# A state product in quarters, a turn and a router in one product, and slots placed a tile sooner, in a retention layer with two expert layers behind it

## The chip, the cores and the metric

One core of a Trainium2 chip runs the whole program. The metric is the device time of one execution in microseconds (us). A core has TensorE for matrix products, VectorE and ScalarE for elementwise work, GpSimd (POOL in the profile) for elementwise work and indirect transfers, SyncE (SP) for issuing transfers, and 16 DMA engines.

## The reference

Three layers follow one another. The first is a linear attention with a decaying state, over 4 batches, 8 heads, 768 positions and 64 dimensions per head. The other two each send every row of 512 numbers to one of 8 experts; they differ in how the gate is made.

```python
for t in range(S):
    state = gamma[None, :, None, None] * state + np.einsum('bhd,bhe->bhde', k[:, :, t], v[:, :, t])
    y[:, :, t] = scale * np.einsum('bhd,bhde->bhe', q[:, :, t], state)
# first expert layer, of x = y as (3072, 512)
logits = x @ w_gate + modality_bias[modality_id]
e_idx = np.argmax(logits, axis=1)      # gate_w: the softmax at e_idx
h = np.maximum(x[mask] @ w1[e], 0.0)
out[mask] = gate_w[mask, None] * (h @ w2[e])
# second expert layer: the same, with a second factor sigmoid(x @ w_output_gate)[e]
```

## The kernel before

**Tiles.** The 768 positions are cut into C = 6 chunks of 128, and with B = 4 batches that makes NT = 24 tiles of 128 rows and 8 heads. Tile t = 4c + b, counted from 0. The heads are taken as four pairs; the two heads of a pair stand in the low and the high 64 of 128 partitions. Within a chunk the attention is a masked product of scores, and a state of 64x64 per head and batch carries what came before.

**TensorE's queue in the attention stage.** In the call of `tile(c, b)` for tile t, TensorE does, in this order: `scores` of t (L412, eight products of 64 rows); `turn_x` of t-2 (L467, four transposes of xT, so that x stands by rows); `route_x` of t-2 (`router`, L456, four products that add up eight logits); `carry_in` of t-1 (L426, the state product: q, scaled by its decay, times the state of the chunk before; not in chunk 0); `attend` of t-1 (L438, scores times v, added to the same y in PSUM, then L449, the update of the state; no update in the last chunk). In the third tile of a chunk `count_chunk` (L496, L497) follows, which counts the rows per expert in the chunk before. y, the sums of the state update, x and the logits each have one PSUM bank. The state of a pair stands as one 128x128 matrix with two filled 64x64 blocks on the diagonal and zeros beside them.

**The others.** VectorE does in `tile(c, b)`: `weigh` (k times its decay, L1063; scores times the mask, L1068, in two halves), `move_state` of t-1 (decay, L1079, then the sum with the update, L1085, one instruction per half of the partitions), `add_bias` of t-2 (L1092, waits for `lg_ready`). Behind this come, once in a chunk, `choose` (the best expert of each row), `weigh_chunk` and `place` (each row's slot in its expert's region of a table in DRAM, L1141). ScalarE copies y to xT (`keep_xT`, L697) and x to x_sb (`keep_x`, L705), and sends it to DRAM. GpSimd scales q (`decay_q`, L871) and scatters the entries of placed rows into the slot table (`place_x`, L882), one indirect transfer per tile. SP loads q, k and v of a tile, 1 MB, as soon as the update of the tile four before has ended (L324).

**The handover.** After chunk 3 is placed, the largest expert so far is chosen (`choose_first`, `first_rows`). SP then loads its first two weight parts (L344), waits until the scatters of chunks 0 to 3 have landed (L380), and reads the first 256 slots (L381). GpSimd gathers their rows (L931), TensorE turns them (L535) and begins the expert products (L562), with the turn and route of tile 23 and the count of chunk 5 in between. All weights are split into a high and a low part (L722, L1175).

The order is written out by hand; semaphores hold the engines together.

## Time and profile before

| what | us |
|---|---|
| median of 3 runs | 899.61 |
| lowest, highest | 897.82, 901.65 |
| the profiled execution | 898.65 |
| its span, first to last instruction | 896.8 |
| TensorE busy in the span | 864.9 |
| GpSimd, VectorE, ScalarE busy | 469.7, 331.9, 314.7 |

The mean granted clock of TensorE over the span is 0.987 of full speed. The attention stage ends at about 130 us of the span; then follow the first expert layer, its routing for the second and the second expert layer. An fp32 product appears in the profile as two passes (two weight loads and two MATMULs), so eight products are sixteen instructions; a transpose is one. Passes that run side by side overlap, and "busy" counts such time once.

### The profile page before, as it was taken

What the parts mean: (1) busy time and instruction counts of PE and PEld (TensorE: products, weight loads), DVE (VectorE), ACT (ScalarE), POOL (GpSimd) and SP (SyncE); (2) the same over time, 40 slices, a digit from 0 to 9 for tenths busy, and PEclk for the clock granted to TensorE, in tenths of its full rate; (3) what the DMA queues carried; (4) which work ended last, traced back from release to release, by engine and by line L of the source; (5) the groups of instructions that cost most, each with busy time, mean ns of one, the idle gap of its engine ahead of it and who ended that gap; (6) DMA issues with size and microseconds to landing.
All of it is one profiled execution on the core that took longest, in us unless ns stands there. A gap on an engine that the chain in (4) does not pass through costs nothing.

```text
span 896.8 us, 18653 instructions
## 1 busy us (share of the span) xinstructions
PE 864.9 (96%) x5279; PEld 717.8 (80%) x5280; DVE 331.9 (37%) x554; ACT 314.7 (35%) x558; POOL 469.7 (52%) x456
## 2 busy tenths in 40 slices
PE   8999998999999999999999899999999999999993
PEld 5899986888888888888887568888888888888882
DVE  4888876430000340000014873344300583343400
ACT  1222254433334334334344113334343343433431
POOL 4455556664444644444446226665554666656553
PEclk9999999999999999999999979999999999999997
DMA  7888982640110331101114133444311463433100
GB/s 291 301 245 267 234 275 58 212 164 23 47 35 26 121 139 36 47 25 45 32 35 132 65 106 135 133 136 129 125 46 39 139 206 117 140 121 105 60 23 23
DMA packets 34445, 103.98 MB, mean 116 GB/s; under 512 B 10362, under 2 KB 10522, under 8 KB 31856
## 3 DMA queue, kind: packets, MB, share of 16 engines
q1 hardware_dynamic: 17120, 71.47, 26.0%
q0 software_dynamic: 10096, 25.71, 8.2%
q10 hardware_dynamic: 7200, 6.41, 2.1%
q8 instruction: 18, 0.29, 0.1%
q14 instruction: 11, 0.09, 0.0%
HBM read 87.39 MB, written 20.89 MB: 121 GB/s over the span
## 4 chain that ended last, share of the span: by engine, by line
PE 87%; DMA 3%; issue 3%; DVE 2%; POOL 2%; ACT 1%; ACTq 0%; SPq 0%; POOLq 0%; DVEq 0%
PE ps L562 22%; PE ps L588 22%; PE ps L567 11%; PE ps L593 11%; PE ps L574 5%; PE ps L456 4%; PE ps L535 3%; PE ps L412 2%; PE ps L438 2%; PE ps L426 2%; DMA qkv_sb<-qkv 1%; PE ps L600 1%; PE ps L402 1%; PE ps L467 1%; DMA xg<-x_rows,gather_idx 1%
## 5 line engine op out<-in xcount | busy, mean ns | idle before, releaser
L1411 DVE CAST w_all<-stage 128x1024 f32 (+1 forms) x80 | 77.1, 964 | 460.0 <-PE ps L567 377.6
L562 PE MATMUL ps<-w_all,x_hi 128*128 (+1 forms) x864 | 216.1, 402 | 2.4 <-ACT x_hi L753 1.6
L588 PE MATMUL ps<-w_all,h_hi 128*128 (+1 forms) x864 | 214.0, 400 | 2.6 <-ACT h_hi L768 2.6
L562 PEld LDWEIGHTS ps<-w_all,x_hi 128*128 128x128 f32 x864 | 159.5, 190 | 37.1 <-issue 2.6
L588 PEld LDWEIGHTS ps<-w_all,h_hi 128*128 128x128 f32 x864 | 158.9, 189 | 36.5 <-issue 3.1
L939 POOL TENSOR_TENSOR x_lo<-x_full,x_hi 128x512 fp32r<-128x512 f32 x57 | 79.1, 1387 | 152.5 <-ACT x_full L756 152.5
L946 POOL TENSOR_TENSOR h_lo<-h_full,h_hi 128x512 fp32r<-128x512 f32 x108 | 143.4, 1350 | 26.4 <-ACT h_hi L768 25.6
L1413 DVE TENSOR_TENSOR w_all<-stage,w_all 128x1024 f32 (+1 forms) x80 | 120.5, 1507 | 10.9 <-DVE w_all L1411 0.5
L760 ACT ACTIVATE h_sb<-ps 128x1024 f32<-128x1024 f32 x54 | 55.4, 1026 | 168.9 <-PE ps L567 168.9
L567 PE MATMUL ps<-w_all,x_lo 128*128 (+1 forms) x432 | 109.3, 395 | 0.0
L593 PE MATMUL ps<-w_all,h_lo 128*128 (+1 forms) x432 | 109.1, 394 | 0.0
L567 PEld LDWEIGHTS ps<-w_all,x_lo 128*128 128x128 f32 x432 | 81.3, 188 | 19.3
L593 PEld LDWEIGHTS ps<-w_all,h_lo 128*128 128x128 f32 x432 | 81.4, 188 | 19.0
L767 ACT ACTIVATE h_full<-ps 128x512 f32<-128x512 f32 x108 | 65.0, 602 | 43.1 <-issue 42.4
L768 ACT ACTIVATE h_hi<-ps 128x512 fp32r<-128x512 f32 x108 | 65.8, 609 | 0.0
L871 POOL TENSOR_TENSOR qd_sb<-qkv_sb,decay_sb 128x512 f32<-128x512 f32 x24 | 38.9, 1622 | 49.3 <-PE ps L438 43.9
L958 POOL DMA_INDIRECT out<-y_sb,scatter_idx x28 | 36.3, 1295 | 46.5 <-ACT y_sb L788 36.4
L788 ACT ACTIVATE y_sb<-ps,gate_of 128x512 f32<-128x512 f32 x28 | 19.3, 689 | 117.6 <-PE ps L593 117.6
L958 POOL DMA_INDIRECT y_rows<-y_sb,scatter_idx x26 | 31.0, 1191 | 56.4 <-ACT y_sb L788 51.3
L574 PE MATMUL ps<-fixed_sb,h_sb 128*128 128x128 f32 x432 | 56.8, 274 | 0.4 <-ACT h_sb L760 0.4
L788 ACT ACTIVATE y_sb<-ps,meta 128x512 f32<-128x512 f32 x26 | 17.9, 689 | 108.0 <-PE ps L593 108.0
L574 PEld LDWEIGHTS ps<-fixed_sb,h_sb 128*128 128x128 f32 x432 | 50.6, 146 | 4.2 <-ACT h_sb L760 0.6
(225 smaller groups left out, 869.1 us busy)
## 6 DMA issues: line engine op xcount, KB each, us to landing
stage<-weights SPq DMA_DIRECT2D x88, 512.0 KB, 4.0
qkv_sb<-qkv SPq DMA_DIRECT2D x20, 1024.0 KB, 7.1
x_rows<-x_sb ACTq DMA_DIRECT2D x24, 256.0 KB, 6.2
qkv_sb<-qkv SPq DMA_DIRECT2D x4, 768.0 KB, 6.7
decay_sb<-decay SPq DMA_DIRECT2D x1, 774.0 KB, 9.4
xg<-x_rows,gather_idx POOLq DMA_INDIRECT x29
out<-y_sb,scatter_idx POOLq DMA_INDIRECT x28, 2.8
xg<-y_rows,gather_idx POOLq DMA_INDIRECT x27, 3.5
```

Of the source, the lines that this page charges most:

```text
L562: pe.matmul(ps[:, H_BANK + n], x_hi[:, k * P:(k + 1) * P], w[:, cols_at(off, k * FF + n * 512)], start=first, stop=False)
L567: mm = pe.matmul(ps[:, H_BANK + n], x_lo[:, k * P:(k + 1) * P], w_hi[:, cols_at(off, k * FF + n * 512)], start=False, stop=(k == KD - 1))
L574: mm = pe.transpose(ps[:, HT_BANK + f // 4, f % 4 * P:(f % 4 + 1) * P], h_sb[:, f * P:(f + 1) * P], ident)
L588: pe.matmul(ps[:, O_BANK], h_hi[:, f * P:(f + 1) * P], w[:, cols_at(off, KD * FF + f * DM)], start=first, stop=False)
L593: mm = pe.matmul(ps[:, O_BANK], h_lo[:, f * P:(f + 1) * P], w_hi[:, cols_at(off, KD * FF + f * DM)], start=False, stop=(f == KF - 1))
L767: nc.scalar.activation(h_full[:, cols], ps[:, HT_BANK + i], ACT.Copy)
L768: nc.scalar.activation(h_hi[:, cols], ps[:, HT_BANK + i], ACT.Copy).then_inc(hhi_ready[m], 1)
L939: nc.gpsimd.tensor_tensor(x_lo[:], x_full[:], x_hi[:].bitcast(F32), ALU.subtract)\
L946: nc.gpsimd.tensor_tensor(h_lo[:, cols], h_full[:, cols], h_hi[:, cols].bitcast(F32), ALU.subtract).then_inc(hlo_ready[m], 1)
L958: pool.indirect_dma_start(target, bass.IndirectOffsetOnAxis(ap=scatter_idx[:], axis=0), y_sb[:], None, bounds_check=bound, oob_is_err=Fals ...
L1411: v.tensor_copy(w_hi[:, cols], raw).then_inc(whi_ready, 1)
L1413: v.tensor_tensor(w_lo[:, cols], raw, w_hi[:, cols].bitcast(F32), ALU.subtract).then_inc(w_ready, 1)
```

## The change

It has four parts.

State product. The state keeps 64 columns per pair in place of 128: the head in the low partitions and the head in the high ones, one above the other, without the zeros. `carry_in` makes eight products of 64x64 weights, each over one quarter of the array. `quarter(p, hh)` says where the product of pair p and half hh is written: the partitions' half is (hh + p) % 2, the bank is that of hh (y has two banks now, 2 and 3), the columns are those of p // 2. `attend` writes to the same places. The features of x come out in another order of heads, and the host reorders the rows of the first layer's gate and first weights to it. `move_state` works on 256 columns in place of 512, and its sum is one instruction in place of two.

Turn and route. A `turner` of 136 columns for each quarter of the features holds the identity and the eight gate columns. One product per quarter gives 128 columns of x by rows and 8 partial logits. `route_x` is gone. VectorE adds the four partial logits in a reduction, then the bias; `add_bias` waits until ScalarE has copied x, and stands ahead of `move_state`.

Chunk 3 sooner. `place(3)` follows `weigh_chunk(3)` in the third tile of chunk 4; `choose_first` and `first_rows` stand in the fourth tile of it, and `describe_first` in the first of chunk 5. GpSimd scatters chunk 2 two tiles at a time in the first two tiles of chunk 4, and the tiles of chunk 3 as two and two on either side of the q scaling of tile 20.

The turner is made once, by ScalarE, ahead of its loop.

```diff
-        state = early("state", [P, B, PAIRS, P])
+        state = early("state", [P, B, PAIRS, D])
+        turner = early("turner", [P, KD, P + E])
+        def quarter(p, hh):
+            col = (hh + p) % 2
+            return slice(hh * D, (hh + 1) * D), slice(col * D, (col + 1) * D), Y_BANK + hh, slice(p // 2 * P, (p // 2 + 1) * P)
...
                 for p in range(PAIRS):
-                    pe.matmul(ps[:, Y_BANK, p * P:(p + 1) * P], state[:, b, p], qd_sb[:, b % 2, p],
-                              start=(p == 0), stop=False)
+                    for hh in range(2):
+                        rows, half, bank, cols = quarter(p, hh)
+                        pe.matmul(ps[half, bank, cols], state[rows, b, p], qd_sb[rows, b % 2, p],
+                                  start=(p < 2), stop=False)
...
-                        h, half = 2 * p + hh, slice(hh * D, (hh + 1) * D)
-                        mm = pe.matmul(ps[half, Y_BANK, cols], qkv_sb[:, b, 2, h * D:(h + 1) * D], at_sb[:, b % 2, h],
-                                       start=(fresh and p == 0), stop=(p == PAIRS - 1))
+                        h = 2 * p + hh
+                        _, half, bank, cols = quarter(p, hh)
+                        mm = pe.matmul(ps[half, bank, cols], qkv_sb[:, b, 2, h * D:(h + 1) * D], at_sb[:, b % 2, h],
+                                       start=(fresh and p < 2), stop=(p >= 2))
...
                 wait(pe, x_ready, t)
-                for k in range(KD):
-                    mm = pe.transpose(ps[:, X_ROWS_BANK, k * P:(k + 1) * P], xT[:, b % 2, k * P:(k + 1) * P], ident)
-                mm.then_inc(x_turned, 1)
-
-            def route_x(c, b):
-                t = c * B + b
                 wait(pe, lg_added, t)
-                router(LG_BANK, xT[:, b % 2], slice(0, E)).then_inc(lg_ready, 1)
+                for k in range(KD):
+                    mm = pe.matmul(turned_x[:, k, 0:P + E], xT[:, b % 2, k * P:(k + 1) * P], turner[:, k],
+                                   start=True, stop=True)
+                mm.then_inc(x_turned, 1)
...
                 for b in range(B):
                     decay_q(c, b)
-                    if c > 1:
+                    if 1 < c < C - 2:
                         place_x(c - 2, [b])
+                    if c == C - 2 and b < 2:
+                        place_x(c - 2, [2 * b, 2 * b + 1])
...
+            place_x(C - 3, [0, 1])
             decay_q(C - 1, 0)
-            place_x(C - 3, range(B))
+            place_x(C - 3, [2, 3])
...
-                for hh in range(2):
-                    r = slice(hh * D, (hh + 1) * D)
-                    ins = v.tensor_tensor(state[r, b, :, r], state_d[r, :, r],
-                                          ps[r, S_BANK, 0:PAIRS * D].rearrange("p (a n) -> p a n", n=D), ALU.add)
-                ins.then_inc(state_ready, 1)
+                v.tensor_tensor(state[:, b], state_d, ps[:, S_BANK, 0:PAIRS * D].rearrange("p (a n) -> p a n", n=D),
+                                ALU.add).then_inc(state_ready, 1)
             def add_bias(c, b):
-                dve.wait_ge(lg_ready, t + 1)
-                v.tensor_tensor(lg1[:, b], ps[:, LG_BANK, 0:E],
-                                bias_of[:, at(t)].rearrange("p a n -> p (a n)"), ALU.add).then_inc(lg_added, 1)
+                dve.wait_ge(x_ready, t + 1)
+                link(v.tensor_reduce(lg1[:, b], turned_x[:, :, P:P + E].rearrange("p k e -> p e k"), AXX, ALU.add))
+                v.tensor_tensor(lg1[:, b], lg1[:, b], bias_of[:, at(t)].rearrange("p a n -> p (a n)"), ALU.add)\
+                 .then_inc(lg_added, 1)
...
-                    if c > 0 and b == 3:
+                    if c > 0 and b == (2 if c == PICK + 1 else 3):
                         place(c - 1)
+                    if c == PICK + 1 and b == 3:
+                        choose_first()
+                        first_rows()
```

TensorE's queue around the end of the third tile of chunk 1, before, from the state product to the turn of the next tile (sizes are output partitions by moving columns; `waits` names the semaphores):

```order
L426 MATMUL ps<-qd_sb,state 128x128 [waits state_ready,xT_ready,qd_ready]
L426 MATMUL ps<-qd_sb,state 128x128 x3
L438 MATMUL ps<-at_sb,qkv_sb 64x128 [waits at_ready]
L438 MATMUL ps<-at_sb,qkv_sb 64x128 x7
L449 MATMUL ps<-qkv_sb,kd_sb 64x64 [waits state_ready,kd_ready]
L449 MATMUL ps<-qkv_sb,kd_sb 64x64 x7
L496 MATMUL ps<-a_oh,ones_r 128x32 [waits chunk_onehot]
L497 MATMUL ps<-a_oh,from_r 128x32
L412 MATMUL ps<-qkv_sb 128x128 [waits at_ready,qkv_in3]
L412 MATMUL ps<-qkv_sb 128x128 x7
L467 MATMUL ps<-fixed_sb,xT 128x128 [waits x_ready,xT_ready]
L467 MATMUL ps<-fixed_sb,xT 128x128 x3
```

The same place now:

```order
L458 MATMUL ps<-qkv_sb,kd_sb 64x64 [waits state_ready,kd_ready]
L458 MATMUL ps<-qkv_sb,kd_sb 64x64 x7
L499 MATMUL ps<-a_oh,ones_r 128x32 [waits chunk_onehot]
L500 MATMUL ps<-a_oh,from_r 128x32
L419 MATMUL ps<-qkv_sb 128x128 [waits at_ready,qkv_in3]
L419 MATMUL ps<-qkv_sb 128x128 x7
L477 MATMUL ps<-turner,xT 128x136 [waits lg_added,x_ready,xT_ready]
L477 MATMUL ps<-turner,xT 128x136 x3
L435 MATMUL ps<-qd_sb,state 64x128 [waits state_ready,xT_ready,qd_ready]
L435 MATMUL ps<-qd_sb,state 64x128 x7
L447 MATMUL ps<-at_sb,qkv_sb 64x128 [waits at_ready]
L447 MATMUL ps<-at_sb,qkv_sb 64x128 x7
```

The four state products became eight with 64 output partitions; between the scores and the state product one group of four products stands where two stood, and the wait for `lg_added` is at its head.

GpSimd's queue in chunk 4 and the first tiles of chunk 5, before (`qd_sb` is the q scaling, `slots` a scatter of one tile):

```order
L871 TENSOR_TENSOR qd_sb<-qkv_sb,decay_sb 128x512 [waits y_ready,qkv_in3]
L882 DMA slots<-entries,slot_idx 24704x4 [waits x_placed]
L871 TENSOR_TENSOR qd_sb<-qkv_sb,decay_sb 128x512 [waits y_ready,qkv_in0]
L882 DMA slots<-entries,slot_idx 24704x4 [waits x_placed]
L882 DMA slots<-entries,slot_idx 24704x4 x3
L871 TENSOR_TENSOR qd_sb<-qkv_sb,decay_sb 128x512 [waits y_ready,qkv_in1]
```

and now:

```order
L882 TENSOR_TENSOR qd_sb<-qkv_sb,decay_sb 128x512 [waits y_ready,qkv_in3]
L893 DMA slots<-entries,slot_idx 24704x4 [waits x_placed]
L893 DMA slots<-entries,slot_idx 24704x4
L882 TENSOR_TENSOR qd_sb<-qkv_sb,decay_sb 128x512 [waits y_ready,qkv_in0]
L893 DMA slots<-entries,slot_idx 24704x4 [waits x_placed]
L893 DMA slots<-entries,slot_idx 24704x4
```

Before, the four scatters of chunk 3 stood behind the q scaling of tile 20; two of them now stand ahead of it, and the last scatter of chunk 2 no longer stands between the q scalings of tiles 19 and 20.

VectorE's queue in chunk 4 now, from the third tile's state sum on:

```order
L1097 TENSOR_TENSOR state<-state_d,ps 128x256
L1138 TENSOR_REDUCE a_sum<-a_ex 128x4
L1140 SCALAR_TENSOR_TENSOR a_inc<-fixed_sb,ps 128x32
L1141 TENSOR_SCALAR a_sum<-a_sum 128x4
L1142 TENSOR_TENSOR a_pos<-a_inc,ps 128x32
L1143 RECIPROCAL entries<-a_sum 128x4
L1147 TENSOR_TENSOR a_cand<-a_pos,a_base 128x32
L1149 TENSOR_TENSOR a_cand<-a_cand,a_oh 128x32
L1150 TENSOR_TENSOR a_base<-a_base,a_inc 128x8
L1152 TENSOR_REDUCE a_max<-a_cand 128x4
L1153 CAST slot_idx<-a_max 128x4
L1077 TENSOR_TENSOR kd_sb<-qkv_sb,decay_sb 128x512
```

The five rows of `place` (L1147 to L1153) stand straight behind those of `weigh_chunk`; before, a whole tile's rows stood between them.

## Rows read from the trace of the kernel before

**Rows 1.** The page: TensorE's busy time, and its busy tenths in 40 slices.
```profile
PE 864.9 (96%) x5279; PEld 717.8 (80%) x5280; DVE 331.9 (37%) x554; ACT 314.7 (35%) x558; POOL 469.7 (52%) x456
...
PE   8999998999999999999999899999999999999993
```
**Rows 2.** By stretch: busy PE, PEld, DVE, ACT, POOL; granted clock, DMA share, GB/s.
```profile
36.57:121.47 84.90, 84.90 (x1138) 79.30 (x1134) 69.26 (x192) 20.65 (x39) 44.78 (x34) 1.00 0.88 250
18.50:36.57 18.07, 17.17 (x252) 15.96 (x249) 15.72 (x36) 4.79 (x9) 8.42 (x10) 1.00 0.87 301
22.46:26.42 3.96, 3.96 (x64) 3.75 (x60) 3.49 (x8) 1.20 (x3) 3.66 (x6) 1.00 0.86 311
```
**Rows 3.** Timeline of TensorE, tile 16: start, duration, line; next scores at 92.03.
```profile
87.08 1.16 PE L412 MATMUL ps<-qkv_sb 64*128 64x128 f32 x16
...
88.17 0.66 PE L467 MATMUL ps<-fixed_sb,xT 128*128 128x128 f32 x4
...
88.67 0.96 PE L456 MATMUL ps<-gates_sb,xT 128*128 128x8 f32 x8
...
89.48 1.14 PE L426 MATMUL ps<-qd_sb,state 128*128 128x128 f32 x8
...
90.55 1.09 PE L438 MATMUL ps<-at_sb,qkv_sb 128*64 128x128 f32 x16
...
91.47 0.64 PE L449 MATMUL ps<-qkv_sb,kd_sb 128*64 128x64 f32 x16
```
**Rows 4.** Groups by line, 0 to 180 us: busy, mean ns of one.
```profile
L438 PE MATMUL ps<-at_sb,qkv_sb 128*64 128x128 f32 x384 | 26.3, 279 | 0.0
...
L426 PE MATMUL ps<-qd_sb,state 128*128 128x128 f32 x160 | 22.7, 285 | 0.0
L438 PEld LDWEIGHTS ps<-at_sb,qkv_sb 128*64 128x64 f32 x384 | 20.5, 136 | 2.9 <-issue 0.4
```
**Rows 5.** Timeline of the other engines beside the same tile.
```profile
86.73 0.69 DVE L1079 TENSOR_TENSOR state_d<-state,decay_sb 128x512 f32<-128x512 f32 x1 [0.86 <-PE ps L438]
...
87.46 0.85 DVE L1085 TENSOR_TENSOR state<-state_d,ps 64x256 f32<-64x256 f32 x2
...
88.87 0.60 ACT L705 ACTIVATE x_sb<-ps 128x512 f32<-128x512 f32 x1 [1.53 <-PE ps L467]
```
**Rows 6.** Timeline of all engines before tile 6: its load, the wait for logits.
```profile
26.53 10.47 SPq L324 DMA_DIRECT2D qkv_sb<-qkv  x3
...
33.10 1.06 PE L456 MATMUL ps<-gates_sb,xT 128*128 128x8 f32 x8 [0.81 <-DVE lg L1092]
```
**Rows 7.** Tile qkv_sb, transfers issued from 24 to 34 us (two loads).
```profile
DMA to landing us min/median/max: 8.5/9.0/9.4
```
**Rows 8.** The same, issued from 18 to 24 us (two loads).
```profile
DMA to landing us min/median/max: 5.1/5.2/5.3
```
**Rows 9.** The same, issued from 40 to 96 us (eleven loads).
```profile
DMA to landing us min/median/max: 5.4/7.0/8.5
```
**Rows 10.** Timeline of GpSimd, the scatters of chunk 3 and the first gather.
```profile
110.34 0.99 POOL L882 DMA_INDIRECT slots<-entries,slot_idx  x1 [1.64 <-DVE slot_idx L1141]
...
114.20 0.97 POOL L882 DMA_INDIRECT slots<-entries,slot_idx  x1 [0.30 <-issue]
...
121.38 1.27 POOL L871 TENSOR_TENSOR qd_sb<-qkv_sb,decay_sb 128x512 f32<-128x512 f32 x1 [3.22 <-PE ps L438]
...
126.46 1.11 POOL L931 DMA_INDIRECT xg<-x_rows,gather_idx  x1 [0.84 <-POOL gather_idx L927]
```
**Rows 11.** Timeline, 120 to 137 us: scores of tile 23, slots read, gather turned, count.
```profile
121.47 1.16 PE L412 MATMUL ps<-qkv_sb 64*128 64x128 f32 x16
...
121.77 0.41 SPq L381 DMA_DIRECT2D meta<-slots  x1
...
130.87 0.66 PE L535 MATMUL ps<-fixed_sb,xg 128*128 128x128 f32 x4 [0.66 <-DMA xg<-x_rows,gather_idx]
...
136.48 0.19 PEld L496 LDWEIGHTS ps<-a_oh,ones_r 128*128 128x128 f32 x1 [0.31 <-DVE a_oh L1118]
```

44 lines of the change are left out of this document (22 added, 22 removed).

## The prediction, made before the changed kernel had run

> **What bounds the kernel now.** I read the page's totals first: TensorE is busy for 864.9 of 896.8 us, and in 40 slices of the span it shows nine tenths or more in all but four, the last among them [rows 1]. So the kernel goes as fast as TensorE's own queue, and a change pays if it takes work out of that queue. All edits lie in the attention stage, in the first 130 us. The table by stretches says who sets the pace there: from the scores of tile 6 at 36.57 to those of tile 23 at 121.47, TensorE is busy 84.90 of 84.90 us at a granted clock of 1.00, VectorE 69.26, GpSimd 44.78, ScalarE 20.65, and the DMA engines 0.88 of the time at 250 GB/s [rows 2]. TensorE is the bound, and DMA and VectorE are the two that could take its place.
>
> The timeline of one tile (16, counted from 0) gives TensorE's steps from start to start [rows 3]: scores 1.09 us, x turned 0.50, router 0.81, state product 1.07, attend 0.92, state update 0.56 to the next scores at 92.03; together 4.95. A tile with the chunk's count has 0.33 more. 17 intervals in 84.9 us make 4.99 on average.
>
> **State product.** Four 128x128 products (8 instructions, since an fp32 product shows as two passes) take 1.07 us. Now there are eight 64x64 ones, so 16 passes. What they cost depends on how many of the array's four quarters work at the same time. The rows give the prices of one and of two: the state product's 8 instructions of 285 ns lie in 1.14 us, two in flight; attend's 16 of 279 ns, in alternating column halves, lie in 1.09 us, four in flight [rows 4]. So two column halves with the same 128 rows run side by side, each at full pace. The scores, 16 instructions of 64 rows in 1.16 us, show the same for row halves [rows 3]. No row shows both splits together. Bounds: all four quarters side by side is two rounds of two passes; only two at a time is four rounds, the 1.07 of now. Attend's 0.92 us for four rounds includes a change of array shape, so 0.115 a round and pass: two rounds are 4 x 0.115 = 0.46 us. The change adds one shape to the sequence of a tile (64x128, 128x128, 64x64, 128x64 instead of three). The router's 8 passes, with no change of shape behind them, take 0.81, the state product's 8, with one, 1.07 [rows 3]: a change costs between 0 and 0.26 us. I take 0.15, a little over the middle. Sum 0.61, so **0.46 saved**; ends: 0.6 saved and 0.15 lost (no overlap of quarters beyond pairs, plus the change). I take the overlap because both splits by themselves show it in full. Attend now writes its halves in the order low, high, high, low. Neighbours still lie in different halves two by two, so the pairs stand; I add 0.03 (0 to 0.2).
>
> Attend's 16 weight loads, all of 128 rows, take 136 ns each and lie in 20.5 / 24 = 0.85 us, over its products and over each other [rows 4]. The Trainium skill's page "TensorE: Matmul & The Clock Gate" (Part 3, Packing small matmuls) says instead that a weight load overlaps a product in flight only where the row group differs. By that rule quarters of the same rows wait for each other, and only two of the four run together. By the measured rows the stage is 0.61 us, by the rule it is that of rival 2 below, and the time 897.5.
>
> **Turn and route in one.** 4 transposes (0.50) and 4 router products (0.81) become 4 products of 136 columns, the turner moving over xT. The nearest row is the state product: 4 products of 128 columns, 1.07; times 136/128 is 1.13. So 1.31 - 1.13 = **0.18 saved** per tile; ends 0.1 and 0.35 (if the extra in 1.07 is due to its neighbour).
>
> **TensorE's tile**: 4.95 - 0.46 - 0.18 + 0.03 = 4.34, call it 0.61 saved.
>
> **Who could be late next.** VectorE: state_d 0.69 now on 512 columns becomes 256, about 0.40; the two state additions (0.85 in all) become one of 128x256, about 0.42 [rows 5]; a reduction of 32 numbers and its link wait add about 0.3. From 69.26/17 = 4.07 busy per tile [rows 2] that is 3.65, below 4.34. Its add_bias now waits for ScalarE's copy of x and stands ahead of move_state. Queued behind it are state_d and the state sum; waiting for those are only the update of the next tile and a state product three tiles on. Scores of t end, the x product 1.13 later, copy 0.60 [rows 5] and about 0.3 for the two handovers: the logits are added at about 2.5, when attend's end (1.13 + 0.61 + 0.95 = 2.7) is not there yet. So the new wait costs nothing; with no such cover it would cost its 0.7 us. Chunk 3's tile carries both weigh_chunk and place on VectorE, about 1 us extra, once; the attention weights have a whole tile of slack, so 0. ScalarE makes the turner once, before the first y is done: 0.
>
> DMA: each tile loads 1 MB and writes 0.25 MB. A load for tile t is issued when the update of t-4 ends, so it has two tiles' time. At 4.95 that is 9.9 us against landings of 5.4 / 7.0 / 8.5 (min, median, max of eleven) [rows 9]; at 4.34 it is 8.7. A tile's 1 MB and 0.25 MB are 1.31 million bytes. The first chunk has no state product and ran at 3.96 per tile (22.46 to 26.42, 311 GB/s) [rows 2], with landings of 5.1 to 5.3 [rows 8]; so DMA can feed 4.34. But with traffic 14% denser, the longest landings pass 8.7 sometimes. I put 3 tiles at 0.5 us: **+1.5** (0 to 5).
>
> **The first tiles.** TensorE starts on time as before. Tile 6 starts at 36.57 [rows 2], but its load, issued at 26.53 [rows 6], is one of two with landings of 8.5 to 9.4 us [rows 7] and so there only at 35.0 to 35.9, together with the emptying of the slot table. Also 0.81 us of waiting for the logit addition lies just before, at 33.10 [rows 6]; add_bias stands earlier now, so it goes. TensorE's own work gains more before tile 6 than the load does: the load moves only by its earlier issue. I take **-1.2** for all up to tile 6 (-0.6 to -2.7).
>
> **Tiles 6 to 23**: 17 x 0.61 = **-10.4**. Behind tile 23's scores: two turns with routes and two state products, 2 x 0.61 = **-1.2**.
>
> **Chunk 3 sooner.** Its slots were computed in the fourth tile of chunk 4, scattered from 110.34 to 114.20 [rows 10], and landed for SP's read at 121.77 [rows 11]; the gather was issued at 126.46 [rows 10], and TensorE waited 0.66 us for it at 130.87 [rows 11]. Now place(3) follows the count one tile sooner, two scatters go ahead of the next q decay and two behind it (about 1.0 us each, [rows 10]). GpSimd's q decay for tile 20 moves behind two scatters, 2.6 us, and it has some 4 us until TensorE asks. The gather then is limited by GpSimd's last q decay (done at 122.65, [rows 10]), over 2 us sooner relative to TensorE. So **-0.66**. The choice of the first expert comes a tile sooner too; no weight wait is seen now, so 0.
>
> **Tile 23 at the end.** Inside the first expert product stands tile 23's turn: -0.18. But the count of chunk 5, waiting 0.31 us now for VectorE's one-hot [rows 11], depends on x copied (0.60), reduced and added, where it hung on the router product alone: about 0.8 more, less what stands between. **+0.4** net of the turn.
>
> **Sum**: -1.2 - 10.4 - 1.2 - 0.66 + 0.4 + 1.5 = -11.6 us. Everything behind 131 us follows TensorE's queue [rows 1] and moves forward as a whole. The profiled execution took 898.65, so 887.0; the median of three, 899.61, lies 1.0 above, so 888.0 there. I take 887.5, between the two.
>
> **Rivals.**
> 1. DMA sets the pace. For it: 0.88 busy already, 250 GB/s. At the 301 GB/s of the stretch up to tile 6 [rows 2] a tile's 1.31 MB needs 4.35 us, and if writes keep it at 280, 4.68: 0.27 saved per tile. 17 x 0.27 + 1.2 + 1.2 + 0.3 = 7.3, so 892. Against it: 311 GB/s at 3.96 a tile. 15%.
> 2. Quarters run in pairs only: state product 1.07 + 0.15. Per tile 4.95 - 0.18 + 0.15 + 0.03, nothing gained. 17 x 0, start -0.8, gather -0.66, end +0.4: about 897.5. That is also the case in which the split doesn't do what it says. 9%.
> 3. Slower: the eight quarter products run one by one, since the row half and the column half both alternate and each change drains. Place: the state product, 16 passes x 0.115 = 1.84 us, plus 0.15, so 0.92 more than now. 20 x 0.92 = 18.4, less 19 x 0.15 for turn and attend and 0.6 for the start, the gather and the end: 913.5. It decides from a state product over 1.22 us (1.07 + 0.18 - 0.03). Against it are attend and the scores. 4%.
> 4. The attention stage ends 11 us sooner, but a transfer in the handover (the weights of the first expert, or the gathers two and three, for which TensorE waits now as well) doesn't move with it. Half would be lost: 893. 8%.
> The forecast itself gets 64%.
>
> **Range.** Best case: 0.75 saved per tile and no late load, 881.5. Upwards it takes in rivals 1 and 4: 893.5. Left out are 2, 3 and little else. What a measurement can tell from no change is 0.5%, 4.5 us: faster is the forecast, rival 1 and rival 4 nearly in full, 0.85; same is rival 2 and the weak ends of 1 and 4, 0.10; slower rival 3 and the unforeseen, 0.05.
>
> **What would show it.** State product: 16 instructions of TensorE in about 0.6 us, from its first start to attend's. Turn: 8 instructions in 1.0 to 1.15. Scores to scores 4.3 to 4.4 in the middle of the stage, and rows without idle time before the scores; idle time released by the load of qkv there is rival 1. Tile 23's scores at 109 to 111 us instead of 121.47 [rows 11]. No wait for the first gather. The forecast is wrong if TensorE's wait moves to add_bias or to the one-hot, if the clock granted between 20 and 130 us falls under 1.00, or if the 11 us are there at 130 us and gone by 170.

## The result and the profile after

The changed kernel takes 892.30 us (median of 16 runs, 888.03 to 896.14) against 899.49 (16 runs, 895.65 to 905.10) for the kernel before, timed beside it: 7.2 us less, ratio 0.9922 with a 95% interval of 0.9905 to 0.9939. That is faster by more than half a per cent and inside the range, but 4.8 us above the forecast: about three fifths of the gain came. The profiled execution took 895.25 us, 3.0 above the median, where that of before lay 0.8 below its own.

| stretch (first starts) | before | after | forecast |
|---|---|---|---|
| start to scores of tile 6 | 36.57 | 35.33 | -1.2 |
| to scores of tile 23 | 84.90 | 77.56 | -10.4 + 1.5 |
| to the first product of turned h | 20.44 | 20.50 | -1.2 - 0.66 + 0.4 |
| 25 blocks of the first expert layer | 345.04 | 346.08 | 0 |
| from there to the same point of the second | 49.89 | 54.13 | 0 |
| span | 896.8 | 893.4 | -11.6 |

The page, first TensorE's busy time and then its 40 slices, answers to [rows 1]: the engine is as full as before, with less work.

```profile
PE 857.1 (96%) x5343; PEld 704.0 (79%) x5344; DVE 333.8 (37%) x558; ACT 315.2 (35%) x560; POOL 461.2 (52%) x456
...
PE   8999979999999999999998999999999999999993
```

The table by stretches (columns as in [rows 2]) of the changed kernel: tiles 6 to 23, the two halves of the handover, and the routing between the layers.

```profile
35.33:112.89 77.56, 74.39 (x1203) 65.26 (x1203) 71.83 (x200) 21.16 (x40) 39.65 (x34) 1.00 0.89 281
...
112.89:121.15 8.26, 6.69 (x97) 5.51 (x97) 6.99 (x19) 5.93 (x9) 4.88 (x5) 1.00 0.90 291
121.15:133.39 12.24, 8.73 (x43) 6.73 (x44) 6.68 (x22) 6.42 (x10) 8.68 (x8) 0.97 0.67 185
...
479.47:533.60 54.13, 47.54 (x228) 31.98 (x227) 42.24 (x83) 8.33 (x19) 14.24 (x11) 0.84 0.25 81
```

The same of the kernel before, for the last three:

```profile
121.47:130.87 9.40, 8.00 (x89) 7.18 (x89) 7.83 (x24) 6.42 (x10) 4.68 (x5) 1.00 0.85 291
130.87:141.91 11.04, 8.68 (x47) 6.79 (x47) 6.30 (x20) 5.94 (x9) 7.52 (x8) 1.00 0.69 204
...
486.95:536.84 49.89, 44.51 (x228) 29.95 (x227) 42.52 (x83) 8.46 (x19) 14.51 (x11) 0.90 0.28 89
```

Three things are to be seen. In tiles 6 to 23 TensorE's work fell by 84.90 - 74.39 = 10.51 us, the forecast's 10.4; but 3.17 us of waiting, of which there was none, came in. VectorE's busy time did not fall to 62, it rose from 69.26 to 71.83, 4.23 a tile. In the handover TensorE's work fell by 16.68 - 15.42 = 1.26 us, again as forecast (1.2), and waits took all of it. Between the layers the stretch took 4.2 us more, 3.0 of them busy time of TensorE, at a granted clock of 0.84 against 0.90; the section on e11 comes back to it.

**The tile.** TensorE's timeline of tile 17, which is like the tile of [rows 3]; the next scores start at 89.22.

```profile
84.91 1.16 PE L419 MATMUL ps<-qkv_sb 64*128 64x128 f32 x16
86.00 1.19 PE L477 MATMUL ps<-turner,xT 128*128 128x136 f32 x8
87.13 0.67 PE L435 MATMUL ps<-qd_sb,state 64*64 64x128 f32 x16
87.73 1.09 PE L447 MATMUL ps<-at_sb,qkv_sb 128*64 128x128 f32 x16
88.65 0.63 PE L458 MATMUL ps<-qkv_sb,kd_sb 128*64 128x64 f32 x16
```

From start to start: scores 1.09, turn with route 1.13 (was 1.31), state product 0.60 (was 1.07), attend 0.92, update 0.57; 4.31 in all, where the forecast had 4.34. The quarters do run four at a time: of the 16 passes at 87.13 four each start within 0.02 us of one another, and the groups of four 0.11 to 0.16 us apart. Two at a time, as in attend, would be 0.92 us.

**What waits.** TensorE's waits between 30 and 110 us (total, times, longest). The one for a load stands just before tile 6's scores, outside the 3.17 us.

```profile
PE ps L419 <- DVE at_sb L1082: 2.5, 5, 1.0
PE ps L419 <- DMA qkv_sb<-qkv: 0.9, 1, 0.9
PE ps L477 <- DVE lg L1104: 0.5, 2, 0.3
```

VectorE's groups between 36 and 110 us (busy, mean ns of one). L1104 adds the bias to 8 logits; its last row here gives min, median and max from 18 to 112 us.

```profile
L1082 DVE TENSOR_TENSOR at_sb<-ps,decay_sb 128x512 f32<-128x512 f32 x32 | 20.5, 681 | 0.3 <-DVE t_early L1180 0.3
L1077 DVE TENSOR_TENSOR kd_sb<-qkv_sb,decay_sb 128x512 f32<-128x512 f32 x14 | 11.6, 827 | 0.5 <-issue 0.2
L1104 DVE TENSOR_TENSOR lg<-lg,bias_of 128x8 f32<-128x8 f32 x17 | 8.7, 511 | 0.6
...
L1126 DVE TENSOR_TENSOR a_cand<-lg,a_max 128x32 f32<-128x32 f32 x5 | 2.5, 510 | 0.2
```
```profile
L1104 DVE TENSOR_TENSOR lg<-lg,bias_of x20: 166/168/1266, 21.7 to 108.5; 128x8 f32<-128x8 f32 x20
```

The same group of the kernel before, where the logits came from PSUM, and k's scaling:

```profile
L1063 DVE TENSOR_TENSOR kd_sb<-qkv_sb,decay_sb 128x512 f32<-128x512 f32 x14 | 9.6, 688 | 0.2
L1092 DVE TENSOR_TENSOR lg<-ps,bias_of 128x8 f32<-128x8 f32 x15 | 2.5, 167 | 0.5
```

Adding 8 numbers takes 0.5 us in the mean now, 0.167 before. The median is still 168 ns: most additions are quick, and some take up to 1.27 us. The timeline of tile 7 tells why: GpSimd's scaling of q starts at 44.58 for 1.27 us, and the addition, which starts at 44.60, takes 1.27 as well.

```profile
44.39 0.18 DVE L1103 TENSOR_REDUCE lg<-ps 128x8 f32<-128x32 f32 x1
...
44.58 1.27 POOL L882 TENSOR_TENSOR qd_sb<-qkv_sb,decay_sb 128x512 f32<-128x512 f32 x1 [3.57 <-PE ps L447]
44.60 1.27 DVE L1104 TENSOR_TENSOR lg<-lg,bias_of 128x8 f32<-128x8 f32 x1
```

The addition got its sum from PSUM before; now both of its operands are in SBUF, like those of k's scaling. The masking, L1082, has one in PSUM and keeps its 681 ns. The Trainium skill, page "SBUF — State Buffer" (section Who interferes with whom), says that an instruction of VectorE with two inputs in SBUF contends with one of GpSimd that reads SBUF, and that the order of issue decides which of them is blocked. The trace agrees: 1.27 beside 1.27 us.

The kernel before shows the other order. There the end of attend released both engines, VectorE's scaling of the state began first, and it was GpSimd that took longer (1.71 us in the mean over the same 74 us, 1.35 now):

```profile
91.69 0.69 DVE L1079 TENSOR_TENSOR state_d<-state,decay_sb 128x512 f32<-128x512 f32 x1 [0.38 <-PE ps L438]
91.80 1.71 POOL L871 TENSOR_TENSOR qd_sb<-qkv_sb,decay_sb 128x512 f32<-128x512 f32 x1 [0.61 <-PE ps L438]
```

So the change did not bring the contention; it handed much of it from GpSimd, which had time to spare, to VectorE, which had little. The addition could start 3.2 us after the tile's scores (e6 below); in the changed kernel VectorE mostly comes to it at 3.3 to 5.3, and GpSimd's scaling starts from 4.1 on.

VectorE's excess in the three groups is (511 - 167) x 17 + (827 - 688) x 14 + (510 - 192) x 5 ns = 9.4 us (192 ns is a like instruction on 32 columns, L1127). That is near the 9.8 by which 71.83 lies above the 62.1 forecast, but not the whole account: two more instructions, of placing (L1147) and of the choice of the first expert (L1159), have 2.4 us of excess, and the forecast's other prices were some 2 us too high (0.3 for the reduction, which takes 0.18).

### The profile page after: what moved, and what is told of

Its sections match the earlier page's. It is cut to its first block, busy times and chain, and to the rows that moved or that the text cites. A ratio compares the mean times of both kernels' runs of the same rounds, so it can differ in the third digit from the quotient of the medians.

```text
span 893.4 us, 18788 instructions
## 1 busy us (share of the span) xinstructions
PE 857.1 (96%) x5343; PEld 704.0 (79%) x5344; DVE 333.8 (37%) x558; ACT 315.2 (35%) x560; POOL 461.2 (52%) x456
## 4 chain that ended last, share of the span: by engine, by line
PE 84%; DVE 5%; DMA 3%; issue 3%; POOL 1%; ACT 1%; POOLq 0%; SPq 0%; DVEq 0%; ACTq 0%
PE ps L565 22%; PE ps L591 22%; PE ps L570 11%; PE ps L596 11%; PE ps L577 5%; PE ps L538 3%; PE ps L465 2%; PE ps L477 2%; PE ps L419 1%; PE ps L447 1%; PE ps L409 1%; PE ps L603 1%; DMA qkv_sb<-qkv 1%; DVE at_sb L1082 1%; DMA x_rows<-x_sb 1%
## 5 line engine op out<-in xcount | busy, mean ns | idle before, releaser
L1422 DVE CAST w_all<-stage 128x1024 f32 (+1 forms) x80 | 74.9, 936 | 460.1 <-PE ps L570 376.7
L953 POOL TENSOR_TENSOR x_lo<-x_full,x_hi 128x512 fp32r<-128x512 f32 x57 | 77.8, 1365 | 150.4 <-ACT x_full L767 150.4
L1424 DVE TENSOR_TENSOR w_all<-stage,w_all 128x1024 f32 (+1 forms) x80 | 123.6, 1545 | 10.5
L882 POOL TENSOR_TENSOR qd_sb<-qkv_sb,decay_sb 128x512 f32<-128x512 f32 x24 | 33.1, 1379 | 44.9 <-PE ps L447 27.1
```

The source lines that it names most:

```text
L953: nc.gpsimd.tensor_tensor(x_lo[:], x_full[:], x_hi[:].bitcast(F32), ALU.subtract)\
L1422: v.tensor_copy(w_hi[:, cols], raw).then_inc(whi_ready, 1)
L1424: v.tensor_tensor(w_lo[:, cols], raw, w_hi[:, cols].bitcast(F32), ALU.subtract).then_inc(w_ready, 1)
```

## The experiments

The theory: the 3.1 us missing at the first product of turned h are waits for VectorE, which GpSimd holds up and which chunk 3's placing makes worse (1.7 above the 1.5 allowed for loads), and a handover that is timed by its gathers (1.5). Rivals: the loads, the clock, and one of the edits being worth nothing. All runs in one table; "6 to 23" and "23 to h" are the second and third stretch above, from the one profiled execution of each; ratios are to the kernel before, timed beside each. The outputs of e6, e7 and e10 are not the reference's.

| kernel | ratio (95%) | 6 to 23 | 23 to h |
|---|---|---|---|
| before | 1 | 84.90 | 20.44 |
| changed | 0.9922 (0.9905 to 0.9939) | 77.56 | 20.50 |
| e1, state whole | 1.0041 (1.0022 to 1.0061) | 87.20 | 19.63 |
| e2, turn and route apart | 0.9925 (0.9904 to 0.9947) | 79.01 | 20.72 |
| e3, chunk 3 late | 0.9925 (0.9907 to 0.9943) | 75.52 | 23.58 |
| e4, sum in PSUM | 0.9933 (0.9917 to 0.9949) | 76.92 | 21.03 |
| e5, gather first | 0.9954 (0.9930 to 0.9977) | 77.10 | 21.18 |
| e6, short q | 0.9799 (0.9765 to 0.9832) | 76.77 | 23.71 |
| e7, light loads | 0.9908 (0.9882 to 0.9935) | 77.44 | 20.12 |
| e8, products ahead of gather 2 | 0.9950 (0.9926 to 0.9974) | 80.15 | 23.31 |
| e9, q later | 0.9964 (0.9941 to 0.9986) | 77.72 | 21.49 |
| e10, q later, light loads | 0.9918 (0.9889 to 0.9948) | 77.47 | 24.56 |
| e11, changed, again | 0.9933 (0.9913 to 0.9952) | 78.69 | 20.97 |
| e12, products ahead of gather 1 | 0.9915 (0.9889 to 0.9941) | 79.34 | 20.47 |

The changed kernel, e5, e8, e11 and e12 have the same program up to tile 23, and their stages took 77.10 to 80.15 us. So one record's stage time says little within 3 us. What scatters is mainly the loads and the writes of x: within tiles 6 to 23 TensorE waited for loads 0 us in the changed kernel's record, 0.3 to 0.6 in e5, e11 and e12, and 3.3 in e8. What repeats are the steps of tiles 19 and 20, 5.16 to 5.34 and 4.76 to 4.98 us in all five.

**e1: the changed kernel with the state product as before.**

```diff
-                    for hh in range(2):
-                        rows, half, bank, cols = quarter(p, hh)
-                        pe.matmul(ps[half, bank, cols], state[rows, b, p], qd_sb[rows, b % 2, p],
-                                  start=(p < 2), stop=False)
+                    pe.matmul(ps[:, Y_BANK, p * P:(p + 1) * P], state[:, b, p], qd_sb[:, b % 2, p],
+                              start=(p == 0), stop=False)
...
```

> The changed kernel with the state product as it was before (four 128x128 products, one y bank, the old order of features, 512 columns of state decay); the other parts of the change stay. If the quarters are worth what their stage shows (0.60 us against 1.07 a tile), a steady tile goes from 4.30 back to about 4.77 us, tile 6 to tile 23 takes about 5 us more than the 77.56 us of the changed kernel (17 x 0.47 = 8.0, less up to 3 us of its waits, which more time per tile covers), and the whole is 6 to 8 us slower than the changed kernel, close to the kernel before (ratio 0.998 to 1.002). The rival, that VectorE or the loads take most of what the quarters give, has it within 3 us of the changed kernel (ratio under 0.996).

904.16 us, 3.5 slower than before. By the ratios that is 10.7 us slower than the changed kernel, more than the 6 to 8 expected. VectorE, which has the 512 columns of the state back and the reduction on top, is busy 28.75 of 30 us, and TensorE waits for it (waits from 30 to 110 us, then the stretch 60 to 90):

```profile
PE ps L419 <- DVE at_sb L1079: 6.8, 8, 1.5
```
```profile
60.00:90.00 30.00, 27.42 (x380) 25.37 (x376) 28.75 (x70) 6.85 (x14) 13.25 (x11) 1.00 0.84 258
```

So without the quarters the rest of the change is a loss, though TensorE's steady tile is 4.59 us here and was 4.95. The quarters relieve VectorE too: of the 9.6 us that the stage takes longer here, 5.4 are TensorE's work and 4.3 its waits.

**e2: turn and route apart again.** The edit also puts back VectorE's single addition from PSUM and its place behind the state sum.

```diff
-                    mm = pe.matmul(turned_x[:, k, 0:P + E], xT[:, b % 2, k * P:(k + 1) * P], turner[:, k],
-                                   start=True, stop=True)
...
+                    mm = pe.transpose(ps[:, X_ROWS_BANK, k * P:(k + 1) * P], xT[:, b % 2, k * P:(k + 1) * P], ident)
...
+                router(LG_BANK, xT[:, b % 2], slice(0, E)).then_inc(lg_ready, 1)
...
+                v.tensor_tensor(lg1[:, b], ps[:, LG_BANK, 0:E],
+                                bias_of[:, at(t)].rearrange("p a n -> p (a n)"), ALU.add).then_inc(lg_added, 1)
```

> The changed kernel with the turn and the router as two groups of products again, the logit addition as one instruction that reads PSUM, waiting for the router and standing behind the state sum; quarters and chunk 3 sooner stay. By the prediction's steps TensorE's steady tile is 4.30 + 0.19 = 4.49 us and the whole 3.5 us slower than the changed kernel (ratio 0.996). The rival: joining them cost VectorE about as much as it saved TensorE, since its second, SBUF-only addition waits for GpSimd; then TensorE's waits for VectorE (3 us in all) vanish here, and the time is within 1.5 us of the changed kernel (ratio 0.991 to 0.994).

The rival: no difference from the changed kernel's time that the intervals (2 us either way) can tell. The steady tile takes 4.56 us, 0.26 more, so joining does save that on TensorE, 4.1 us in the stage. But VectorE is busy 24.49 us from 60 to 90 where it has 27.51 in the changed kernel, and TensorE's waits from 30 to 110 us come to 1.6 us (1.1 of them for a load) in place of 3.9. Most of what joining saves is waited out again, above all in tiles 19 to 21. The run does not tell how much of this is the second addition and how much its place ahead of the state's scaling: joining with the addition behind the state sum was not tried.

**e3: chunk 3 placed and scattered where it was before.**

```diff
-                    if c > 0 and b == (2 if c == PICK + 1 else 3):
+                    if c > 0 and b == 3:
                         place(c - 1)
```

> The changed kernel with chunk 3 placed, scattered and looked at when it was before. The prediction's step: TensorE waits again about 0.7 to 1.5 us for the first gather, so 0.7 to 1.5 us slower than the changed kernel (ratio 0.993 to 0.994). The rival: place and the choice, pressed into tiles 18 and 19 on VectorE, cost TensorE its two waits there for the attention weights (0.96 and 0.60 us in the profile of the changed kernel), and without them the stage up to tile 23 is 1.6 us shorter; then the time is equal (0.992).

Both sides of this edit can be read. The steps of tiles 19 and 20, 5.33 and 4.98 in the changed kernel, are 4.30 both and have no wait, and tiles 6 to 23 take 75.52 us, 1.6 less than the shortest of the five records above. In another tile one bias addition took 2.81 us, until two scalings of GpSimd back to back had ended. The handover takes 3.1 more, with TensorE waiting 3.02 us for the first gather. In the changed kernel VectorE, after the placing, chooses the first expert just where GpSimd scales q, and TensorE's next scores wait for the masking:

```profile
99.17 1.16 PE L419 MATMUL ps<-qkv_sb 64*128 64x128 f32 x16 [0.96 <-DVE at_sb L1082]
...
100.06 1.49 DVE L1159 TENSOR_TENSOR f_cnt<-a_base,fixed_sb 128x8 f32<-128x8 f32 x1
100.20 1.31 POOL L882 TENSOR_TENSOR qd_sb<-qkv_sb,decay_sb 128x512 f32<-128x512 f32 x1
...
102.72 1.28 DVE L1082 TENSOR_TENSOR at_sb<-ps,decay_sb 128x512 f32<-128x512 f32 x2
...
104.15 0.60 PE L419 MATMUL ps<-qkv_sb 64*128 64x128 f32 x6 [0.60 <-DVE at_sb L1082]
```

By these records VectorE's instruction starts 0.14 us ahead of GpSimd's and is still the one held up, so the order of recorded starts does not always tell which it will be. At the first product of turned h the early placing is 1.1 to 1.5 us ahead (133.39 and 133.84 against 134.93); the times don't tell them apart.

**e4: the sum of the logits stays in PSUM**, so that the bias addition has one operand there.

```diff
-                link(v.tensor_reduce(lg1[:, b], turned_x[:, :, P:P + E].rearrange("p k e -> p e k"), AXX, ALU.add))
-                v.tensor_tensor(lg1[:, b], lg1[:, b], bias_of[:, at(t)].rearrange("p a n -> p (a n)"), ALU.add)\
+                link(v.tensor_reduce(turned_x[:, 0, P + E:P + 2 * E], turned_x[:, :, P:P + E].rearrange("p k e -> p e k"), AXX, ALU.add))
+                v.tensor_tensor(lg1[:, b], turned_x[:, 0, P + E:P + 2 * E], bias_of[:, at(t)].rearrange("p a n -> p (a n)"), ALU.add)\
                  .then_inc(lg_added, 1)
```

> The changed kernel, with the sum of the four partial logits written to free columns of PSUM, so that the bias addition has one operand in PSUM and one in SBUF and not two in SBUF. Theory: VectorE's second addition (492 ns on average, up to 1266) waits whenever GpSimd scales q at the time; it goes to about 0.17 us for each tile, 18 x 0.32 = 5.8 us of VectorE's time are free between tiles 6 and 23, TensorE's waits for VectorE (2.5 us for the attention weights, 0.5 for the logits) mostly vanish, and the time falls by 1 to 3 us (ratio 0.989 to 0.991). Rival: loads and writes set the pace in those tiles anyhow, then the additions get short and the time stays (0.992).

The addition falls to 166 ns, as the theory has it, and the gain does not come. VectorE's groups, 36 to 110 us:

```profile
L1093 DVE TENSOR_TENSOR state_d<-state,decay_sb 128x256 f32<-128x256 f32 x15 | 11.2, 749 | 0.7 <-PE ps L447 0.4
...
L1104 DVE TENSOR_TENSOR lg<-ps,bias_of 128x8 f32<-128x8 f32 x16 | 2.7, 166 | 0.5
```

The state's scaling, the next instruction with all operands in SBUF, rose from 420 to 749 ns. The wait belongs to GpSimd's 1.27 us and takes whatever VectorE does beside it with all operands in SBUF. TensorE still waits for the masking (2.2 us in tiles 6 to 23), so the rival, loads and writes as the pace, is not what happened either.

**e6: GpSimd scales 16 of q's 512 columns from chunk 1 on.** The wrong y sends rows to other experts, so nothing behind the attention stage compares, the time least of all.

```diff
+                cols = P * PAIRS if isinstance(c, int) and c == 0 else 16
...
```

> The changed kernel, but from chunk 1 on GpSimd scales only 16 of q's 512 columns of a tile (the rest of the scaled q is stale, so the state's share of y is not the reference's). GpSimd's scaling falls from 1.27 us to a few tenths; TensorE's and VectorE's own work is unchanged. Theory (what is missing from the forecast in the attention stage is time that VectorE's instructions with both operands in SBUF spend behind GpSimd's scaling): the bias addition falls from a mean of 492 ns to about 170, the scaled k from 827 to under 700, VectorE's busy time from 3.94 to about 3.5 us a tile, TensorE's waits for at_sb (2.5 us in five) nearly go, and the time from the scores of tile 6 to those of tile 23 falls from 77.56 to about 75; device time 2 to 3 us below the changed kernel. Rival (VectorE's work itself, the counting and placing of chunk 3 put in tile 18, makes the waits): the steps of tiles 19 and 20 stay at 5.3 and 5.0 us, and the stage at 77 or more. Rival (loads): the same stage time with waits for qkv loads in place of those for at_sb.

k's scaling is back at 693 ns, the bias addition at 167, VectorE busy 23.03 us from 60 to 90 in place of 27.51, and no wait for at_sb is left; the steps of tiles 19 and 20 are 4.30 both, so placing by itself costs nothing there and the rival falls. But the stage is at 76.77 us only, since other waits came (30 to 110 us):

```profile
PE ps L419 <- DMA qkv_sb<-qkv: 3.4, 6, 1.2
```

Of these, 2.45 us lie in tiles 6 to 23. That the waits for VectorE go was right, the 75 us were not. Whether loads stand behind VectorE in every execution stays open, since such waits scatter from 0 to 3.3 us where nothing was changed.

**e7: loads of 768 KB in place of 1 MB.**

```diff
-                    load_qkv(c, b)
+                    load_qkv(c, b, parts=3)
```

> The changed kernel, but q, k and v of a tile are loaded without their fourth part (the k in rows, 256 KB of 1 MB) in every chunk, so the k in rows of the first chunk stays in place and the output is not the reference's. The DMA queues carry a quarter less. Theory (VectorE, not the loads, holds the stage up): the one wait of 0.88 us before the scores of tile 6 goes, the rest stays, time from the scores of tile 6 to those of tile 23 within 0.7 us of 77.56, the early tiles perhaps 1 us sooner. Rival (the DMA queues have become the pace of the stage, 892 us in my forecast): the landing of the loads falls well below 8 us, the stage falls by 2 us or more, and the device time by 2 to 4 us.

The stage stays at 77.44 us; the scores of tile 6 are 1.4 us sooner, but in e11 they are so by 1.2. Yet a quarter less of bytes did not relieve the loads, so the run does not decide on them: they did not land sooner, median 8.2 us (issued from 40 to 96 us), against 8.0 of the changed kernel and 7.0 in [rows 9]:

```profile
DMA to landing us min/median/max: 6.0/8.2/9.5
```

Against DMA as the pace of the whole stage speak the waits: 0 to 0.6 us for loads in four of the five records above, with steady tiles of 4.30 us, where that rival had 4.68. In the fifth, e8, loads did cost time (TensorE's waits from 30 to 120 us):

```profile
PE ps L420 <- DMA qkv_sb<-qkv: 5.0, 4, 2.0
```

**e9: GpSimd's scaling put beside VectorE's masking, and e10: the same with the light loads of e7.**

```diff
+                pool.wait_ge(a_ready, t + 1)
```

> The changed kernel with one wait added: GpSimd scales q of a tile only once TensorE has made that tile's scores, so the scaling (1.27 us) runs beside VectorE's masking of the scores, whose larger operand is in PSUM, and not beside the bias addition, the state's scaling and k's scaling, whose operands are all in SBUF. The scaled q is wanted only after the next tile's scores, so TensorE has no reason to wait for it. Theory (VectorE loses time behind GpSimd's scaling because both read SBUF only, and this loss makes the waits for at_sb): the bias addition's mean falls from 492 ns to under 250, the state's scaling stays at 420, k's falls from 827 to about 700, VectorE's busy time from 27.5 to about 25 us of the stretch 60 to 90, TensorE's waits for at_sb from 2.5 us to about 1, the time from the scores of tile 6 to those of tile 23 from 77.56 to about 76.5, the device time by about 1 us. Rival (as in the run with the sum kept in PSUM, the contention only moves to whichever instruction of VectorE comes next, here the masking, 680 ns): the masking grows towards 1.2 us, VectorE's busy time and the stage stay as they are or get worse by up to 2 us.

> The kernel with the later scaling of q and, beside that, the loads of a tile without their fourth part (the k in rows) in every chunk, so that this part stays the first chunk's and the output is not the reference's. It takes away both things that the attention stage waits for in the changed kernel: VectorE's time behind GpSimd, and a quarter of the loads' bytes. Theory (the 3 us by which the attention stage missed its forecast are these two together; either one alone leaves the other): the waits for qkv loads and for at_sb between 30 and 110 us together fall below 1 us, the time from the scores of tile 6 to those of tile 23 to 74.6 to 75.5 us (17 tiles of 4.30 and the counting of three chunks), the device time 2 to 4 us below the changed kernel. Rival (placing a chunk's rows is VectorE's own work and makes the late tiles whatever else is taken away): the steps of tiles 19 and 20 stay near 5.3 and 5.0 us and the stage at 76.5 or more.

The masking kept its 679 ns and the bias addition its 167, but the contention went to k's scaling, which stands next to it, mean 1009 ns. In e9's timeline:

```profile
41.11 1.27 POOL L883 TENSOR_TENSOR qd_sb<-qkv_sb,decay_sb 128x512 f32<-128x512 f32 x1 [3.36 <-PE ps L419]
41.35 1.58 DVE L1078 TENSOR_TENSOR kd_sb<-qkv_sb,decay_sb 128x512 f32<-128x512 f32 x1
```

The rival had the right kind and the wrong victim. VectorE stays at 27.08 us of 30, the stage at 77.72 and, with light loads, 77.47; both expectations of a gain missed. e9 is slower than the changed kernel (0.9964). That the stage's shortfall is these two causes together was therefore not shown: no run took both away.

**e5: the second gather issued one scatter sooner, and e8: eight products on constants ahead of it.**

```diff
-                    place_x(C - 2, [2])
                     gather(1)
-                    place_x(C - 2, [3])
+                    place_x(C - 2, [2, 3])
```
```diff
+                    keep_clock(WARM_HAND, STILL2_BANK)
                     turn_in(1)
```

> The changed kernel with one line moved: GpSimd issues the gather of the second expert block ahead of the scatter of chunk 4's third tile, not behind it. In the changed kernel TensorE waits 2.31 us for that gather (it is issued at 127.32) and its clock is at half from 132.7 for 3.4 us, right behind that wait. Theory (the expected gain was eaten in the handover by GpSimd's queue, which did not get shorter): the gather is issued about 1.8 us sooner, the wait before the turned rows falls to about 0.5 us, the first product of turned h comes at about 131.6 instead of 133.4, and if the half-clock stretch goes with the wait, 1.7 us more. Time 1.5 to 3.5 us below the changed kernel (ratio to before about 0.989). Rival (the wait is covered again by something else, the writes of x or the expert's weights landing): the first product of turned h stays within 0.5 us of 133.4 and the time within 0.5 us of the changed kernel.

> The changed kernel with eight 128x512 products on constants (their results are never read) put ahead of the turning of the second expert block's rows, where TensorE waits 2.31 us for the gather and its clock then falls to half for 3.4 us. Theory (the fall of the clock is made by that idle wait and costs about 1.7 us): the half-clock stretch at 132.7 goes, the first product of turned h stays near 133.4 or comes up to 0.3 us later, and the products behind it are 1.5 us sooner at the fourth block; device time 1 to 1.5 us below the changed kernel. Rival (the clock falls there whatever the engine does, or the stretch is in one execution only): the stretch stays or moves, and the time is within 0.5 us of the changed kernel or above it.

Both missed. In e5 the second gather stood 1.96 us behind the splitting of the first rows (L953) in place of 3.04, but the first rows came 1.4 us later than in the changed kernel's first record (0.9 later in its second, too); in e8 the clock had fallen to half at 125.5 already, in TensorE's wait of 2.49 us for the first rows, and the products came too late to help. Both ratios are above the changed kernel's, by hardly more than the intervals.

**e11: the changed kernel again, and e12: six products on constants ahead of the first gather's rows.**

```diff
                     attend(C - 1, B - 1)
+                    keep_clock(WARM_HAND, 0)
                     turn_in(0)
```

> The changed kernel once more, unaltered, for a second profiled execution beside that of the other runs. It asks what of the record differs from one execution to the next. Theory (the stretches of half clock in the handover and between the layers move about by chance, the tile steps don't): the steps of the steady tiles stay at 4.30, those of tiles 19 and 20 near 5.3 and 5.0, the scores of tile 23 near 112.9; the first product of turned h, the half-clock stretches behind it and the gap between the layers (54.13 before, against 49.89 in the kernel before the change) differ by some us. TensorE waits 1 to 3 us for one of the two first gathers and the clock may fall behind it. Device time about 892 to 894 us, ratio 0.992. Rival (the gap of 54.1 belongs to the changed kernel): it is there again, within 0.5 us, and the half-clock stretches stand where they stood.

> The changed kernel with six 128x512 products on constants (0.22 us each in the record of the kernel with products ahead of the second gather; their results are never read) put behind the last tile's attend and ahead of the turning of the first gathered rows. There TensorE waited 0.82 us in one record of the changed kernel and 2.1 to 3.0 us in other records of near versions, and where it waited 1.76 us or more a stretch of half clock of 3.4 to 6.8 us followed in most. Theory (the handover gives back 1.5 to 3 us of what the tiles gained, in most executions, through the clock that falls behind this wait): the half-clock stretch near 123 goes, the turned rows come no more than 0.3 us later, the first product of turned h comes at 131.5 to 132.5 instead of 133.4 to 133.9; the mean granted clock of the executions rises from 0.9825 to about 0.985, and the time falls 1.5 us or more below the changed kernel, ratio about 0.991. Rival (the handover is bound by the two gathers' issue and landing, so a faster TensorE waits the longer for the second one): the first product of turned h stays at 133 to 134, the wait for the second gather grows to 2 us or more, and the time stays within 1 us of the changed kernel (ratio 0.992 to 0.994).

The changed kernel's handover, first record (TensorE's timeline):

```profile
121.15 0.66 PE L538 MATMUL ps<-fixed_sb,xg 128*128 128x128 f32 x4 [0.82 <-DMA xg<-x_rows,gather_idx]
122.49 1.20 PE L565 MATMUL ps<-w_all,x_hi 128*128 128x512 f32 x4 [0.69 <-ACT x_hi L764]
...
132.59 1.01 PE L538 MATMUL ps<-fixed_sb,xg 128*128 128x128 f32 x4 [2.31 <-DMA xg<-x_rows,gather_idx]
```

second record, e11:

```profile
122.08 0.66 PE L538 MATMUL ps<-fixed_sb,xg 128*128 128x128 f32 x4 [1.77 <-DMA xg<-x_rows,gather_idx]
123.42 1.75 PE L565 MATMUL ps<-w_all,x_hi 128*128 128x512 f32 x4 [0.69 <-ACT x_hi L764]
...
133.07 0.66 PE L538 MATMUL ps<-fixed_sb,xg 128*128 128x128 f32 x4 [0.44 <-DMA xg<-x_rows,gather_idx]
```

and e12:

```profile
121.34 1.47 PE L410 MATMUL ps<-still 128*128 128x512 bf16 x6
123.43 0.66 PE L539 MATMUL ps<-fixed_sb,xg 128*128 128x128 f32 x4 [0.62 <-DMA xg<-x_rows,gather_idx]
124.77 1.20 PE L566 MATMUL ps<-w_all,x_hi 128*128 128x512 f32 x4 [0.69 <-ACT x_hi L766]
...
133.94 0.65 PE L539 MATMUL ps<-fixed_sb,xg 128*128 128x128 f32 x4 [1.41 <-DMA xg<-x_rows,gather_idx]
```

In e11 TensorE waits 1.77 us for the first rows, and its clock is at half (1.2 of 2.4 GHz) from 123.8 on, seen in 1.75 us for products that take 1.20; then it arrives late and hardly waits for the second rows. In e12 the half-clock stretch is gone, as the theory had it, and nothing is won: it waits 1.41 us for the second rows instead, and from the scores of tile 23 to turned h it is 20.47 us, as it was in the kernel before. That is the rival: the gathers time the handover. Its median, 891.10 us against 898.89, is where the theory had it, but not to be told from the changed kernel's; its runs' mean clock is 0.9857, as in the 16 runs of the changed kernel (0.9855; 0.9825 in the six of e11).

Why the first gather gained nothing can be read too. It was issued 2.2 us after tile 23's scores in the first record, where [rows 10] and [rows 11] have 5.0, so it did move forward as forecast (3.7 in e11):

```profile
115.11 1.54 POOL L945 DMA_INDIRECT xg<-x_rows,gather_idx  x1 [0.84 <-POOL gather_idx L941]
```

But from this issue to the turning of its rows it took 6.0 us (5.6 in e11), against 4.4 before. What slows it was not tried.

e11 itself repeats the attention stage as expected: steps of 4.30, of 5.33 and 4.98 for tiles 19 and 20, the scores of tile 23 at 112.87; its median is 894.82 us. Between the layers e11 took 51.80 us and e12 48.79, with code there that is the changed kernel's:

```profile
479.97:531.77 51.80, 44.28 (x225) 29.89 (x227) 41.78 (x83) 8.28 (x18) 15.03 (x11) 0.90 0.26 81
```

So the 54.13 does not belong to the change: the same code takes 48.79 to 54.13 us, the less the higher the clock was (0.84, 0.90, and in e12 0.93). Nor does the clock of whole executions differ: 0.9855 in the mean of the changed kernel's 16 runs, 0.9856 in the 63 of the kernel before that stand beside e1 to e12. Whether 1 or 2 us between the layers are the change's stays open, since of the kernel before there is one record, 49.89.

## Why the prediction was right, and where not

**Right.** TensorE bounds the stage, and its work went as worked out: state product 0.60 for 0.61, turn and route 1.13 for 1.13, attend unchanged, 10.51 us less in 17 tiles for 10.4, 1.26 less behind them for 1.2, the start 1.24 sooner for 1.2. That last one is partly luck: tile 6's scores start at 34.18 to 35.88 us in the five records of the same program. The split of the saving is not as worked out either. With the joined turn alone (e1) TensorE's steady tile is 4.59 us, with the quarters alone (e2) 4.56, together 4.30: from 4.95 that is 0.36 and 0.39 by themselves, where 0.18 and 0.43 stood, and 0.65 together, where 0.61 stood. Rivals 2 and 3 (pairs only, one by one) are out: the state product's 16 passes lie in 0.60 us. The rule of the Trainium skill's page "TensorE: Matmul & The Clock Gate" (Part 3), by which quarters of the same rows would wait for each other's weights and the time be 897.5, does not hold for these fp32 quarters: in tile 17 the weight loads of the second group of four start at 87.18 to 87.20, while the first group's passes run from 87.13 to 87.47. The loads landed a little later, 8.0 us for 7.0, and cost TensorE 0.9 us in the first record (2.0 in e11, 5.0 in e8) where 1.5 stood.

That 892.3 lies in the range is owed to its upper end, which rivals 1 (892) and 4 (893) had set. Rival 1 has the number, but not the mechanism: tiles of 4.30 us, not 4.68. Two of the prediction's own signs failed: the scores of tile 23 came at 112.89, not at 109 to 111, and rows without idle time before the scores were not to be had. Of the signs of being wrong, waits for the added logits (0.76 us in tiles 6 to 23) and for the one-hot (0.52 for 0.31) are there, both small.

**The step that failed first** is "From 69.26/17 = 4.07 busy per tile [rows 2] that is 3.65, below 4.34", and what hangs on it, "So the new wait costs nothing" and "the attention weights have a whole tile of slack, so 0". The instructions that the change removes were priced well (the state's scaling 0.42 for 0.40, the state sum 0.42 for 0.42). But the two-step addition put an instruction with both operands in SBUF about where GpSimd's scaling begins, and it takes 0.51 us in the mean, not 0.17; k's scaling takes 0.83 for 0.69, and VectorE has 4.23 us a tile. e4, e6 and e9 show it from three sides. The slack was also reckoned from the mean: in the steps of tiles 19 and 20, into which placing and choosing fall, it was gone, and they took 5.33 and 4.98 us where e3 and e6 have 4.30 twice. Waits came to 3.17 us, for 1.5: 1.7 lost in this record; in the others of the same program they came to 2.8 to 5.5.

**The second** is the handover: "-1.2", "So -0.66" and "+0.4", -1.46 together, was +0.06. The work left the queue as said; I took the gathers to come with it. The first was issued sooner, and landed later after its issue, 6.0 us for 4.4. "No wait for the first gather" came out as 0.82 and 1.77 us of waiting, and that for the second grew from 1.67 to 2.31 in the first record. Rival 4 named this place and gave it 8%; its 893 is near the result, but only a third of the shortfall is its.

**The third** is "moves forward as a whole". The 25 blocks of the first expert layer took 1.04 us more; the cause is open.

Together, from tile to layer: 1.7 + 1.5 + 1.0, less the 0.1 by which TensorE's work fell more, are 4.1 of -11.6; -7.5 is left at the end of the first layer's blocks, and the medians differ by 7.2. That these two are so near is partly luck, as single records scatter by more. The joined turn was wrong in its worth: it saves TensorE 0.26 us per tile beside the quarters, and nothing in the time that the intervals can tell (e2).
